# The mean for queries without keys added by TensorE inside the weighing, and the values' power of two applied by GpSimd

### What does this kernel compute?

```python
def _attn_ref(q, k, v, centroids):          # B=2, H=8, S=768, D=64, 16 clusters
    mask = q_assign[:, :, :, None] == k_assign[:, :, None, :]   # same cluster
    scores = scale * np.matmul(q, k.transpose(0, 1, 3, 2))
    scores = np.where(mask, scores, -1000000000.0)
    scores = scores - np.max(scores, axis=-1, keepdims=True)
    attn = np.exp(scores)
    attn = attn / (np.sum(attn, axis=-1, keepdims=True) + 1e-09)
    return np.matmul(attn, v).astype(np.float32)

x = attn_out.transpose(0, 2, 1, 3).reshape(1536, 512)
x = _moe_ref(x, ...)      # 8 experts, top 1, with tokens that are skipped
return _moe2_ref(x, ...)  # 8 experts, top 1, with an output gate
```

### What was edited?

The number of rows of the score product's second part grows by two, which hold for each query whether it has no key (1) or has one (0); the key side has zeros there, so the scores stay as they are. TensorE sums the values of a head into the bank that also takes the transposed maxima, ScalarE copies two rows of that sum, GpSimd splits them into a high and a low part in three small steps, and six products of 34 rows (`mean`) start the accumulation in `pv` with the sum of the values and the count S for queries without keys, and with zero for the others. So `out` has one division for all, written straight into x by VectorE. The values times their power of two, in float32, are made by GpSimd in place of ScalarE. GpSimd's order changes: `split_sum` is new, `add_up` is gone, and at the end `split_v` of the last head stands ahead of two of the differences.

```diff
@@ -68,7 +68,8 @@
-    ROWS_B = ROWS_MASK + M_PARTS
+    N_ROWS = 2
+    ROWS_B = ROWS_MASK + N_ROWS + M_PARTS
...
@@ -93,7 +94,7 @@
-    mparts = sb("max_parts", [P, T, M_PARTS], BF16)
+    mparts = sb("none_and_max_parts", [P, T, N_ROWS + M_PARTS], BF16)
...
@@ -114,10 +115,12 @@
-    none = [sb(f"no_key{i}", [P, T], F32) for i in range(NB)]
-    o_attn = sb("o_attn", [P, T, D], F32)
-    o_mean = sb("o_mean", [P, T, D], F32)
+    sum_all = sb("v_sum", [P, D], F32)
+    sum_hi = sb("v_sum_hi", [P, D], F32R)
+    sum_off = sb("v_sum_off", [P, D], F32)
+    sums = sb("v_sum_hi_lo", [P, D + 2], F32R)
+    low_row = sb("low_row", [P, 1], F32)
...
@@ -133,8 +136,9 @@
-    pv_o = pv[:, 0:T * (D + 1)].rearrange("p (t c) -> p t c", c=D + 1)
-    pv_s = pv[:, T * (D + 1):T * (D + 1) + D]
+    pv_w = pv[:, 0:T * (D + 2)].rearrange("p (t c) -> p t c", c=D + 2)
+    pv_o = pv_w[:, :, 0:D + 1]
+    turn_s = [turn[i][:, HALF:HALF + D] for i in range(2)]
...
@@ -170,18 +175,19 @@
-    x_done = sem("x_done")
+    sum_steps = sem("sum_steps")
-    MASK_STEPS, MAX_STEPS, OUT_STEPS = 7, 7, 5
-    CONSTS = 5 + 2 * NB
+    MASK_STEPS, MAX_STEPS, OUT_STEPS, SUM_STEPS = 7, 7, 3, 3
+    CONSTS_TO_CLEAR = 7 + 2 * NB
+    CONSTS = CONSTS_TO_CLEAR + NB + 2
-                   ("a", 2, 0), ("a", 2, 1), ("x", 1, 0), ("x", 1, 1), ("x", 1, 2), ("x", 1, 3), ("x", 1, 4), ("b", 2, 0), 
+                   ("a", 2, 0), ("a", 2, 1), ("x", 1, 0), ("x", 1, 1), ("x", 1, 2), ("x", 1, 3), ("s", 0, 0), ("x", 1, 4), ("b", 2, 0), 
...
@@ -378,7 +384,19 @@
-                nc.scalar.activation(QB[h % NB][ROWS_MASK:ROWS_B, :], turn_h[b][0:M_PARTS, 0:S], ACT.Copy).then_inc(turn_free[b], 1)
+                ins = nc.scalar.activation(QB[h % NB][ROWS_MASK:ROWS_B, :], turn_h[b][0:N_ROWS + M_PARTS, 0:S], ACT.Copy)
+                if h == 0:
+                    ins.then_inc(turn_free[b], 1)
+                else:
+                    evac_sum(h, b)
+
+            def evac_sum(h, b):
+                nc.scalar.activation(sum_all[ROWS_MASK:ROWS_MASK + N_ROWS, :], turn_s[b][ROWS_MASK:ROWS_MASK + N_ROWS, :], ACT.Copy).then_inc(turn_free[b], 1)
+
+            def evac_first_sum():
+                b, m = use("s", 0)
+                act.wait_ge(turned[b], m + 1)
+                evac_sum(0, b)
...
@@ -389,7 +407,6 @@
-                nc.scalar.activation(v_of(h), v_of(h), ACT.Copy, scale=v_up).then_inc(v_hi_done, 1)
...
@@ -446,6 +463,7 @@
+                evac_first_sum()
...
@@ -537,17 +555,26 @@
                 if not live(h):
                     return
                 r = h % NB
-                pool.wait_ge(v_hi_done, 2 * h + 2)
+                pool.wait_ge(v_hi_done, h + 1)
+                nc.gpsimd.tensor_tensor(v_of(h), v_of(h), v_up.unsqueeze(2).to_broadcast([P, T, D]), ALU.mult).then_inc(v_by_power, 1)
+                pool.wait_ge(v_by_power, h + 1)
                 nc.gpsimd.tensor_tensor(v_lo[r][:], v_of(h), v_hi[r][:, :, 0:D], ALU.subtract).then_inc(v_lo_done, 1)
 
-            def add_up(h):
-                if not live(h):
-                    return
-                pool.wait_ge(out_steps, OUT_STEPS * h + OUT_STEPS)
-                nc.gpsimd.tensor_tensor(X(h).rearrange("p (m e) d -> p e m d", e=2), *(a[:].rearrange("p (e m) d -> p e m d", e=2) for a in (o_attn, o_mean)), ALU.add).then_inc(x_done, 1)
-
-
-            pool.sem_inc(x_done, 1)
+            def split_sum(h):
+                if not live(h):
+                    return
+                left(pool, *(("m", h) if h > 0 else ("s", 0)))
+                if h == 0:
+                    pool.wait_ge(v_lo_done, 2)
+                else:
+                    pool.wait_ge(p_lo_pool, max(rest_count[o, kt] for o in range(h) for kt in range(T) if not rest_by_dve(o, kt)))
+                if h == HEADS - 1:
+                    pool.wait_ge(p_lo_pool, rest_count[HEADS - 2, T - 2])
+                link = link_from(pool, sum_steps, SUM_STEPS * h)
+                two = lambda a, n=D: a[ROWS_MASK:ROWS_MASK + N_ROWS, 0:n]
+                link(nc.gpsimd.tensor_copy(two(sum_hi), two(sum_all)))
+                link(nc.gpsimd.tensor_tensor(two(sum_off), two(sum_hi).bitcast(F32), two(low_row, 1).to_broadcast([N_ROWS, D]), ALU.mult))
+                link(nc.gpsimd.tensor_tensor(two(sums), two(sum_all), two(sum_off), ALU.subtract))
 
             def begin():
                 v_topmost(0)
...
@@ -557,20 +584,21 @@
                 split_v(0)
                 rest(0, 0, 1)
                 split_v(1)
+                split_sum(0)
                 rest(0, 2, 3, 4, 5)
 
             def step(s):
+                split_sum(s)
                 rest(s, 0, 1, 2)
-                add_up(s - 1)
                 split_v(s + 1)
                 rest(s, 3, 4, 5)
 
             def end():
-                rest(HEADS - 2, 0, 1, 2, 3, 4)
-                add_up(HEADS - 3)
+                split_sum(HEADS - 2)
+                rest(HEADS - 2, 0, 1, 2)
                 split_v(HEADS - 1)
-                add_up(HEADS - 2)
-                add_up(HEADS - 1)
+                rest(HEADS - 2, 3, 4)
+                split_sum(HEADS - 1)
 
             run(begin, step, end)
 
...
@@ -582,6 +610,13 @@
+            nc.vector.memset(low_row[ROWS_MASK:ROWS_MASK + N_ROWS, :], 1.0).then_inc(consts, 1)
+            nc.vector.memset(sums[D:ROWS_MASK + N_ROWS, :].bitcast(F32), 0.0).then_inc(consts, 1)
+            dve.wait_ge(consts, CONSTS_TO_CLEAR)
+            for i in range(NB):
+                nc.vector.memset(KB[i][ROWS_MASK:ROWS_MASK + N_ROWS, :].bitcast(F32), 0.0).then_inc(consts, 1)
+            nc.vector.memset(low_row[ROWS_MASK:ROWS_MASK + 1, :], 0.0).then_inc(consts, 1)
+            nc.vector.memset(sums[ROWS_MASK:ROWS_MASK + 1, D:D + 2].bitcast(F32), float(S)).then_inc(consts, 1)
...
@@ -680,9 +714,9 @@
                 m = mneg[0 if h == 0 else 1]
                 link = link_from(dve, max_steps, MAX_STEPS * h)
                 link(nc.vector.tensor_reduce(m[:, 0, :], mh[:], AX.X, ALU.max, negate=True))
-                link(nc.vector.tensor_scalar(none[r][:], m[:, 0, :], NONE, None, ALU.is_gt))
+                link(nc.vector.tensor_scalar(mparts[:, :, 0:N_ROWS], m[:, 0, :].unsqueeze(2).to_broadcast([P, T, N_ROWS]), NONE, None, ALU.is_gt))
                 link(nc.vector.tensor_scalar(m[:, 1, :], m[:, 0, :], NONE, SHIFT / SCALE, ALU.min, ALU.add))
-                part = lambda n: mparts[:, :, n:n + 1].rearrange("p t o -> p (t o)")
+                part = lambda n: mparts[:, :, N_ROWS + n:N_ROWS + n + 1].rearrange("p t o -> p (t o)")
                 link(nc.vector.tensor_copy(part(0), m[:, 1, :]))
                 link(nc.vector.tensor_tensor(m[:, 2, :], m[:, 1, :], part(0), ALU.subtract))
                 link(nc.vector.tensor_copy(part(1), m[:, 2, :]))
...
@@ -706,14 +740,10 @@
                 dve.wait_ge(pv_hi_done, T * h + T)
                 link = link_from(dve, out_steps, OUT_STEPS * h)
                 bc = lambda a: a.unsqueeze(2).to_broadcast([P, T, D])
-                link(nc.vector.scalar_tensor_tensor(out=denom[:, 0, :], in0=pv_o[:, :, D:D + 1].rearrange("p t o -> p (t o)"), scalar=EPS,
-                                                    in1=none[r][:], op0=ALU.add, op1=ALU.add))
+                link(nc.vector.tensor_scalar(denom[:, 0, :], pv_o[:, :, D:D + 1].rearrange("p t o -> p (t o)"), EPS, v_up, ALU.add, ALU.mult))
                 link(nc.vector.reciprocal(denom[:, 1, :], denom[:, 0, :]))
-                dve.wait_ge(x_done, h + 1)
-                link(nc.vector.scalar_tensor_tensor(out=o_attn[:], in0=pv_o[:, :, 0:D], scalar=v_down, in1=bc(denom[:, 1, :]),
-                                                    op0=ALU.mult, op1=ALU.mult))
-                nc.vector.scalar_tensor_tensor(out=o_mean[:], in0=pv_s.unsqueeze(1).to_broadcast([P, T, D]), scalar=v_scale[:, 3:4],
-                                               in1=bc(none[r][:]), op0=ALU.mult, op1=ALU.mult).then_inc(out_steps, 2)
+                halves = lambda a: a.rearrange("p (e m) d -> p e m d", e=2)
+                nc.vector.tensor_tensor(X(h).rearrange("p (m e) d -> p e m d", e=2), halves(pv_o[:, :, 0:D]), halves(bc(denom[:, 1, :])), ALU.mult).then_inc(out_steps, 1)
 
             def begin():
                 lo(0, 0)
...
@@ -839,9 +869,11 @@
                     return
                 b, _ = use("m", h)
                 bank_free(pe, "m", h)
+                if h > 0:
+                    sum_v(h, b)
                 pe.wait_ge(max_steps, MAX_STEPS * h + MAX_STEPS)
                 for t in range(T):
-                    ins = nc.tensor.transpose(turn_h[b][0:M_PARTS, t * P:(t + 1) * P], mparts[:, t, :], ident_b[:])
+                    ins = nc.tensor.transpose(turn_h[b][0:N_ROWS + M_PARTS, t * P:(t + 1) * P], mparts[:, t, :], ident_b[:])
                 ins.then_inc(turned[b], 1)
 
             def scores(h, *tiles):
...
@@ -862,17 +894,28 @@
                                                  start=(part == 0), stop=(part == 1))
```

(45 more changed lines are left out.)

### What does the profiler show before the change?

The page is one execution under the profiler, slowest core; times in us unless marked ns, Lnnn a source line. Parts: engine busy times, 40 slices in busy tenths (PEclk is TensorE's granted clock), DMA queues, the critical chain, the costliest instruction groups (busy, mean ns, idle before and its releaser), DMA issues. The chain is left out here.

```text
span 657.6 us, 14714 instructions
## 1 busy us (share of the span) xinstructions
PE 633.1 (96%) x5327; PEld 522.3 (79%) x5336; DVE 435.4 (66%) x839; ACT 397.1 (60%) x555; POOL 279.6 (43%) x271
## 2 busy tenths in 40 slices
PE   8799999999999999899999999988999999999995
PEld 5478888888988886489999999646888888788884
DVE  7778888888888777765566655668348347753711
ACT  4488998999989896241345313434548448663722
POOL 4657888788887891131211121002122223312212
PEclk9899999999999999999999999998999999999998
DMA  8954554455543559658489975912753853961100
GB/s 255 211 132 120 128 131 112 104 135 130 127 97 85 157 187 384 250 159 303 167 305 362 339 277 177 386 65 68 268 191 123 300 178 146 341 260 40 34 34 33
DMA packets 59646, 119.95 MB, mean 182 GB/s; under 512 B 8388, under 2 KB 26820, under 8 KB 59585
## 3 DMA queue, kind: packets, MB, share of 16 engines
q1 hardware_dynamic: 52656, 103.09, 48.4%
q0 software_dynamic: 4672, 12.70, 6.0%
q10 hardware_dynamic: 2256, 3.34, 1.6%
HBM read 87.64 MB, written 13.63 MB: 154 GB/s over the span
## 5 line engine op out<-in xcount | busy, mean ns | idle before, releaser
L534 POOL TENSOR_TENSOR probs_lo<-probs,probs_hi 128x768 f16<-128x768 f32 x89 | 145.2, 1651 | 33.7 <-PE pv L896 27.5
L401 ACT ACTIVATE probs<-scores 128x768 f32<-128x768 f32 x96 | 77.6, 808 | 7.8 <-PE scores L861 6.9
L410 ACT ACTIVATE probs_hi<-scores 128x768 f16<-128x768 f32 x96 | 77.7, 810 | 6.9 <-PE pv L886 6.6
L671 DVE TENSOR_REDUCE max_halves<-turn 128x1 f32<-128x512 f32 x96 | 64.7, 686 | 16.3 <-PE turn L834 15.9
L1715 PEld LDWEIGHTS hT_ps_layer<-xT_layer,w 128*128 128x128 f32 x640 | 72.9, 192 | 0.9 <-DVE xT_layer L1517 0.2
L1715 PE MATMUL hT_ps_layer<-xT_layer,w 128*128 128x128 f32 x640 | 73.1, 275 | 0.0
L1309 ACT ACTIVATE w_hi<-w 128x1024 fp32r<-128x1024 f32 x64 | 62.5, 1048 | 15.4 <-issue 13.6
L1785 POOL DMA_INDIRECT out_dram<-x,y_token_layer x17 | 23.4, 1376 | 100.3 <-ACT x L1346 100.3
L1569 DVE TENSOR_TENSOR xT_lo_layer<-rank_ps_layer,xT_hi_layer 128x512 fp32r<-128x512 f32 x16 | 11.1, 692 | 73.7 <-ACT xT_hi_layer L1339 71.4
L861 PE MATMUL scores<-qA,kA 128*128 128x384 f32 x192 | 54.9, 367 | 0.6 <-ACT probs_hi L410 0.6
L1751 PE MATMUL hT_ps_layer<-w_hi,xT_hi_layer 128*128 128x512 f32 x128 | 50.0, 390 | 0.4 <-DVE xT_lo_layer L1531 0.4
(11 more groups left out here) (277 smaller groups left out, 1552.5 us busy)
## 6 DMA issues: line engine op xcount, KB each, us to landing
w<-in_moe_w_dram SPq DMA_DIRECT2D x32, 2048.0 KB, 10.6
qk_raw<-in_q_dram SPq DMA_DIRECT2D x16, 192.0 KB, 2.5
w<-in_v_dram ACTq DMA_DIRECT2D x4, 768.0 KB, 7.3
qB<-qk_hi SPq DMA_DIRECT2D x32, 96.0 KB, 2.3
kB<-qk_hi SPq DMA_DIRECT2D x32, 96.0 KB, 2.2
qA<-qk_hi SPq DMA_DIRECT2D x32, 96.0 KB, 2.5
kA<-qk_hi SPq DMA_DIRECT2D x32, 96.0 KB, 2.2
qA<-qk_lo SPq DMA_DIRECT2D x32, 96.0 KB, 2.2
```

Of the source, the lines that this page charges most:

```text
L401: nc.scalar.activation(probs[slot][:].rearrange("p (n c) -> p n c", n=2), sc[kt % 2][:, :, 0:HALF], ACT.Exp, scale=SCALE).then_inc(probs_f ...
L410: nc.scalar.activation(p_hi[slot][:].rearrange("p (n c) -> p n c", n=2), sc[kt % 2][:, :, 0:HALF], ACT.Exp, scale=SCALE).then_inc(probs_hi ...
L534: nc.gpsimd.tensor_tensor(p_lo[slot][:], probs[slot][:], p_hi[slot][:], ALU.subtract).then_inc(p_lo_pool, 1)
L671: ins = nc.vector.tensor_reduce(mh[:, t + part // 2, 0:1], turn[b][:, 0:WIDE], AX.X, ALU.max)
```

### How fast was the old version?

| what | value |
|---|---|
| time, median of 3 | 659.59 us (659.54 to 661.38) |
| the profiled execution: time | 659.57 us |
| the profiled execution: span | 657.6 us |
| PE busy, whole span | 633.1 us (96%) |
| PEld (weight load) busy | 522.3 us (79%) |
| DVE (VectorE) busy | 435.4 us (66%) |
| ACT (ScalarE) busy | 397.1 us (60%) |
| POOL (GpSimd) busy | 279.6 us (43%) |
| mean granted TensorE clock | 0.991 |

### What was predicted before the run?

The prediction took TensorE to bound attention: 659.6 us plus 10.7 for new products, minus 4 for shorter waits and 2 at the handover, gives 664.3, said as 664.5 us, range 658 to 670.5.

### What happened to the run time?

Run time went up by 4.2%.

The changed kernel takes 688.48 us (median of 4, 684.05 to 689.2), the kernel before 659.57 us (median of 4, 658.35 to 661.38). The ratio is 1.0422, with a 95% interval of 1.0388 to 1.0456: 29 us slower.

The account below looks back on a forecast made before the run.

Parts of the forecast that it names:

- The direction and its reason: Whole kernel: slower by over 0.3%, chance 0.67, because in attention only what TensorE gains or loses counts.
- the six new products: Attention, each head: six 34-row fp32 products of 66 columns, 0.11 us apart, add 0.67 us a head, 10.7 us over 16.
- the sum of the values at no cost: Attention, each head: the 12 products summing the values stay, only moved into the turning bank, with nothing added.
- 4 us of waits: Attention: relieving ScalarE, GpSimd and VectorE removes part of TensorE's short waits, 0.25 us a head, 4 us in all.
- 2 us at the handover: Handover to the experts: the o_mean product (0.62) and GpSimd's addition (1.65) with its handoff go, saving about 2 us once.
- TensorE is the limit: Attention: TensorE is busy 39.95 of 40 us, so other engines' work matters only where TensorE waits for it.
- the prediction's other outcome, 655 us: Attention: ring through ScalarE's exponentials limits, 34-row products load faster, ScalarE's 0.6 us and the end's 2 us show; faster: 0.20.
- the values' product on GpSimd changes nothing: Attention, each head: GpSimd swaps a 1.01 us addition for a product of about 0.90 us, even and off TensorE's path.

### Why was the prediction wrong?

The prediction was 664.5 us (658 to 670.5), slower by 5; the time is 688.48 us, slower by 29. The direction and its reason held. The step that failed is the account of what TensorE's path gains: the forecast's sum held the six new products alone (10.7 us), kept the sum of the values at no cost, had no term for the start, and took back 4 us of waits and 2 us at the handover that did not come back.

**The main cause.** Attention is bound by TensorE, and the change gives TensorE 1.25 us more in each head: 13.98 us from head to head became 15.23. From the turned maxima of head 1 to the last weighing product that is 17.4 of the 29.1 us by which attention ends later. The other 11.7 us are lost once, before the second head's maxima are turned. The experts give 0.7 us back. With five of the six new products left out the kernel took 679.95 us (8.5 less); with two edits that take the new waits out of the start it took 680.32 us (8.2 less). In the two profiled executions the parts are these; the first four rows run from the turned maxima of head 1 to the last weighing product, so 15 heads weigh their values in them:

| part | forecast, us | measured, us |
|---|---|---|
| six new products a head | +10.7 (16 heads) | +11.8 |
| sum of the values | 0 | +3.8 |
| cluster logits, maxima, low weighing | none named | +2.5 |
| shorter waits of TensorE (all its other products) | -4 | -0.6 |
| the start, up to head 1's turned maxima | 0 | +11.7 |
| handover to the experts | -2 | 0 |
| the experts | 0 | -0.7 |

**Right: TensorE is the limit, and the price of the new products.** The prediction put six 34-row fp32 products at 0.67 us a head, from the 0.11 us between cluster-logit products that load 128 rows of weights. Leaving out five of them brought 0.56 us a head, which is 0.11 each. The six cost 0.79 and not 0.67, since from the last of them to the weighing product behind it is 0.21 us. That 34 rows would load faster than 128, on which the prediction's other outcome, 655 us, partly built, is refuted: the loads took 187 ns against 192 for the 128-row ones. The Trainium skill, "TensorE: Matmul & The Clock Gate", section "LDWEIGHTS (loading the stationary operand)", says that a load's time goes by its columns and not by its rows; the trace agrees.

**Right: the values' product on GpSimd changes nothing.** Alone in the kernel before it gave 659.06 us beside 659.37, a ratio of 0.9999.

**Wrong: "the sum over the values stays, only moved".** It went from 0.37 to 0.67 us a head. It now uses 98 of the 128 columns of ones, and a float16 weight load of 98 columns takes 126 ns where one of 128 takes 98. With all 128 columns it fell to 0.46 us, and the heads were 15.03 us apart. What is left above 0.37 lies behind the last of the twelve: 0.125 us to the turned maxima, where it had been 0.03 us to a weighing product. Why that step is longer is open. The same page of the Trainium skill, in "Weight-path perf modes — Fast Weight Load (FWL) and DoubleRow", says that a fast way of loading weights is used only with 128 weights that are not fp32. The trace agrees, with 126 ns at 98 columns and 97 to 98 at 128; no run shows in which way a load was made. The diff showed the slice, and the prediction passed over it.

**Wrong: 4 us back from shorter waits.** The prediction credited 0.25 us a head, because ScalarE, VectorE and GpSimd are relieved. But TensorE was busy for 39.95 of 40 us before, and in the steady heads none of the credit showed (the products that gained nothing took 8.26 us a head before and 8.25 after): VectorE's waits for the products of its long maxima grew from 8.7 to 19.8 us between 60 and 220 us. Instead TensorE's cluster logits, maxima and low weighing took 0.17 us a head more. Part of this is one bank, which is now also held for ScalarE's 0.22 us copy of the sum (1.0 us of waits over 14 heads in the profile, 0.07 a head). The rest of the 0.17 is not explained.

**Wrong: 2 us back at the handover.** The end of `out` did get shorter, by 1.8 us, but the experts' first product came 3.51 us behind the last weighing product in both kernels. TensorE goes through 14 blank products there, and they hide the gain. Before, x was ready at 255.79 us (254.80 + 0.99) and the experts began at 256.24; after, it was ready 2.2 us before they began. This is read from the traces: no run took the blank products away.

**Missing: the start.** The sum had no term for it. The change puts 2.4 us of VectorE's clearing ahead of TensorE's first transposes (they start at 7.47 in place of 4.86 us). And head 0, whose weighing had needed only the values' parts, now needs a chain from TensorE through ScalarE and GpSimd and back: sum, ScalarE's copy, three GpSimd steps behind the split of head 1's values, then the products. TensorE idled 1.27 us at its end. In the profiled execution the granted clock was 0.80 and 0.77 in the stretches 20 to 40 and 40 to 60 us, against 0.96 and 1.00 before; the six products behind the wait took 1.48 us where at full clock they took 0.85. Moving the clearing alone brought 4.0 us and leaving out head 0's chain alone 3.4 by the medians, neither clear of the spread of the runs; both together brought 8.2, which is. How the 11.7 us divide is an estimate: with only the five products left out, all waits of the start in place and the clock low for 3.4 us in place of 20.5, the second head's maxima were turned at 53.87 us. So about 4 of the 11.7 us are the clock of that execution, and about 7 the waits.

**What stays open.** Which gap brings the clock down around 32 us. It was low there for 10.2 us in the changed kernel and when only head 0's chain was left out. It was low for 3.4 us when only the clearing was moved, and just as long when only the 128 columns were restored, which changes nothing in these waits. It was full over 20 to 40 us when only five of the new products were left out (with the first score product as late as 32.89 us). With both edits it was low for 10.2 us again, though the score products had begun as early as before; the moved clearing made TensorE idle for 1.58 us at 22.2 us there. The changed kernel's own runs spread with it: mean clocks of 0.981 to 0.987 go with 688 to 689 us, 0.993 with 684.05.

### What carries over to other kernels?

Where one engine is full, price every instruction that it gains by the distance between starts in its timeline, and give no credit for what other engines lose. Look at the shape of each operand that a "moved" operation takes along: here cutting the columns of a float16 stationary operand from 128 to 98 made each load slower. And price the start as a stage of its own: constants written before the first product, and the first item through a new chain of engines, have no pipeline around them that hides them.

### What did the runs show of the hardware that was not expected?

- A float16 weight load of 98 columns took 126 ns and spaced products 0.046 to 0.048 us apart; one of 128 columns took 98 ns and spaced them 0.031 us.
- An fp32 weight load of 34 rows by 128 columns took 187 ns, as long as one of 96 or 128 rows (190 and 192 ns), and the 66-column products with such loads started 0.11 us apart.
- A VectorE memset over 768 fp32 elements took 0.77 us a tile (2.31 us for three) whether it wrote 2, 3 or 5 partitions.
- The same waits in the start went with 3.4 us of low clock in one profiled execution and 20.5 us in another, worth about 4 us (an estimate from the two starts, 53.87 and 58.75 us). The kernel with both edits of the start ran between 677.88 and 685.24 us.
